# Block inverses without halves after the first, k and b scaled later on GpSimd, and two-batch score products

## The edit

The number of blocks inverted by halves goes from 3 to 1. In GpSimd's slot, `scale_kb` (k and b of a chunk multiplied by `winv_kb`, which DMA brings) moves from the middle of the block's substitution steps to behind them. Each score product used to be taken for one batch of a pair, with 64 weight columns and 32 moving columns, into 64 output partitions; now one matmul has all 128 weight columns (the k and b rows of both batches) and 64 moving columns (both batches), into 128 output partitions. Half of what it writes crosses the batches and is not read. The mask is applied by two operations of 64 partitions each, that pick each batch's own columns, in place of one of 128 partitions.

```diff
-    HALVES, HC = 3, C // 2
+    HALVES, HC = 1, C // 2
...
             if inverts and not first_ones:
                 solve(js[0:PER // 2])
-            if real(c + LEAD + 1):
-                if not first_ones:
-                    scale_a(c + LEAD + 1)
-                scale_kb(c + LEAD + 1)
+            if real(c + LEAD + 1) and not first_ones:
+                scale_a(c + LEAD + 1)
             if inverts and not first_ones:
                 solve(js[PER // 2:])
...
                 done()
+            if real(c + LEAD + 1):
+                scale_kb(c + LEAD + 1)
...
                     for i in range(BP):
-                        for o in range(2):
-                            for z in range(Z):
-                                col, b0 = (i * J + j) * C, j * T + (2 * i + o) * C
-                                ins = mm(ps[half(o), Y0 + z, col:col + C], kbt[part(z), i, j * T + 64 * o:j * T + 64 * o + 64], at[part(z), ca % LEAD, b0:b0 + C],
-                                         start=True, stop=True)
+                        for z in range(Z):
+                            col, b0 = (i * J + j) * 2 * C, j * T + 2 * i * C
+                            ins = mm(ps[:, Y0 + z, col:col + 2 * C], kbt[part(z), i, j * T:(j + 1) * T], at[part(z), ca % LEAD, b0:b0 + 2 * C],
+                                     start=True, stop=True)
...
-                        for o in range(2):
-                            for y in range(Y):
-                                col, b0 = (i * Q + q) * C, q * T + (2 * i + o) * C
-                                ins = mm(ps[half(o), X0 + y, col:col + C], vut[part(y), i, q * T + 64 * o:q * T + 64 * o + 64], rt[part(y), b0:b0 + C],
-                                         start=True, stop=True)
+                        for y in range(Y):
+                            col, b0 = (i * Q + q) * 2 * C, q * T + 2 * i * C
+                            ins = mm(ps[:, X0 + y, col:col + 2 * C], vut[part(y), i, q * T:(q + 1) * T], rt[part(y), b0:b0 + 2 * C],
+                                     start=True, stop=True)
...
+        def masked(dst, bank):
+
+            for o in range(2):
+                rows = slice(2 * C * o, 2 * C * (o + 1))
+                own = ps[rows, bank:bank + 2, 0:2 * H * C].rearrange("p z (m o t) -> p z m o t", o=2, t=C)[:, :, :, o]
+                ins = vec.tensor_tensor(dst[rows], own, mask[rows].unsqueeze(1).unsqueeze(1).to_broadcast([2 * C, 2, H, C]), ALU.mult)
+            return ins
...
-                vec.tensor_tensor(lkt[:, ca % LEAD], scores(Y0), masks, ALU.mult).then_inc(lkb_out, 1)
+                masked(lkt[:, ca % LEAD], Y0).then_inc(lkb_out, 1)
...
-                vec.tensor_tensor(svu[:], scores(X0), masks, ALU.mult).then_inc(svu_out, 1)
+                masked(svu[:], X0).then_inc(svu_out, 1)
```

More of the change, by code:

```diff
@@ L870, in _ @@
         vec = nc.vector
-        def scores(bank):
-            return ps[:, bank:bank + 2, 0:H * C].rearrange("p z (m t) -> p z m t", t=C)
-        masks = mask[:].unsqueeze(1).unsqueeze(1).to_broadcast([T, 2, H, C])
+        def masked(dst, bank):
[4 more added lines that the diff above has]
+            return ins
         def blocks(t):
```

## What the kernel has to compute

```python
for t in range(S):                      # per batch and head, S = 768
    y[:, :, t] = einsum('bhd,bhde->bhe', rt, state)
    Sa = einsum('bhde,bhe->bhd', state, at)
    state = state * wt[:, :, None, :] - einsum('bhd,bhe->bhde', Sa, bt) + einsum('bhd,bhe->bhde', vt, kt)
x = y.transpose(0, 2, 1, 3).reshape(3072, 320)
x = (1 / (1 + exp(-(x @ w_gate))) * (x @ w_val)) @ w_out          # 320 -> 1536 -> 320
h = x @ w_in                                                      # 320 -> 2048
out = (h * (1 / (1 + exp(-1.702 * h)))) @ w_out2                  # 2048 -> 320
```

## The kernel as it stood

| what | value |
| --- | --- |
| time, median of 3 runs | 1196.38 us (1195.56 to 1197.92) |
| profiled execution | 1200.74 us, span 1199.0 us |
| TensorE matmuls busy | 1098.1 us, 92% of the span |
| VectorE busy | 578.5 us, 48% |
| ScalarE busy | 437.1 us, 36% |
| GpSimd busy | 455.6 us, 38% |
| chain that ended last | TensorE 78%, issue 5%, VectorE 5%, ScalarE 3%, GpSimd 2% |
| mean granted TensorE clock | 0.944 of full speed |

### Profiler output for the unedited kernel

One profiled execution on the slowest core, in us unless ns is written; L12 is line 12 of the kernel. 1 busy time (PEld: TensorE's weight loads), 2 busy tenths in 40 slices (PEclk: granted clock), 3 DMA queues, 4 the chain that ended last, 5 costly groups with the idle time before them and its releaser, 6 DMA issues.

```text
span 1199.0 us, 41164 instructions
## 1 busy us (share of the span) xinstructions
PE 1098.1 (92%) x17964; PEld 913.5 (76%) x17964; DVE 578.5 (48%) x830; ACT 437.1 (36%) x738; POOL 455.6 (38%) x731
## 2 busy tenths in 40 slices
PE   3576767989989999999999999889999999999998
PEld 2465666767767777777777777677899999999997
DVE  7545557768545556554634333232434343434343
ACT  2432334445433344433443222143333333333332
POOL 3432139565757675758585500055101010010000
PEclk8666767999989999999999999999999999999999
DMA  6334324766677666666644453597201010100000
GB/s 98 60 61 76 54 48 125 206 161 191 178 186 193 164 160 176 163 159 175 188 135 127 133 177 117 163 329 254 76 1 49 1 48 0 48 0 22 0 22 22
DMA packets 207011, 136.25 MB, mean 114 GB/s; under 512 B 166016, under 2 KB 184192, under 8 KB 206848
## 3 DMA queue, kind: packets, MB, share of 16 engines
q1 hardware_dynamic: 194592, 126.33, 39.5%
q10 hardware_dynamic: 12256, 7.51, 2.3%
HBM read 107.61 MB, written 21.23 MB: 107 GB/s over the span
## 4 chain that ended last, share of the span: by engine, by line
PE 78%; issue 5%; DVE 5%; SPq 3%; ACT 3%; POOL 2%; DMA 2%; ACTq 1%; DVEq 0%; POOLq 0%
PE ps L457 6%; PE ps L446 6%; PE ps L1283 5%; PE ps L1282 5%; PE ps L1281 5%; PE ps L459 4%; PE ps L458 4%; PE ps L1301 4%; PE ps L1300 4%; PE ps L1302 4%; PE ps L503 2%; PE ps L460 2%; PE ps L591 2%; PE ps L461 2%; PE ps L505 2%
## 5 line engine op out<-in xcount | busy, mean ns | idle before, releaser
L187 POOL TENSOR_TENSOR ws<-ws,tmp 128x30 f32<-128x30 f32 (+5 forms) x270 | 160.2, 593 | 21.2
L184 POOL TENSOR_TENSOR tmp<-ws 128x30 f32<-128x30 f32 (+5 forms) x270 | 151.6, 562 | 20.0
L457 PE MATMUL ps<-x_a,gv 128*128 128x512 f32 x288 | 126.8, 440 | 19.6 <-DVE pair L887 11.2
L1363 DVE TENSOR_TENSOR g<-pair,ps 128x512 f32<-128x512 f32 x96 | 66.0, 688 | 134.3 <-ACT pair L1342 134.3
L1118 POOL CAST x_a<-x_in 128x1536 f32 (+1 forms) x6 | 8.8, 1470 | 320.0 <-PE ps L1304 190.4
L1283 PE MATMUL ps<-wo_hi,gv 128*128 128x320 f32 x384 | 118.7, 309 | 0.0
L1282 PE MATMUL ps<-wo_lo,gv 128*128 128x320 f32 x384 | 118.5, 309 | 0.0
L1281 PE MATMUL ps<-wo_hi,gv 128*128 128x320 f32 x384 | 118.2, 308 | 0.0
L459 PE MATMUL ps<-x_a,gv 128*128 128x512 f32 x288 | 115.4, 401 | 0.0
L458 PE MATMUL ps<-x_l,gv 128*128 128x512 f32 x288 | 114.9, 399 | 0.0
L1342 ACT ACTIVATE pair<-ps 128x512 f32<-128x512 f32 x96 | 57.5, 599 | 147.5 <-PE ps L1304 147.5
(11 more groups left out here) (144 smaller groups left out, 2355.4 us busy)
## 6 DMA issues: line engine op xcount, KB each, us to landing
gv<-gv_t SPq DMA_DIRECT2D x60, 768.0 KB, 5.7
wo<-wo_t SPq DMA_DIRECT2D x60, 320.0 KB, 3.4
gv_t<-gv SPq DMA_DIRECT2D x12, 768.0 KB, 4.5
winv_kb<-winv SPq DMA_DIRECT2D x120, 40.0 KB, 2.6
nat_w<-w_dram SPq DMA_DIRECT2D x96, 40.0 KB, 2.3
nat_v<-v_dram SPq DMA_DIRECT2D x192, 20.0 KB, 1.9
nat_r<-r_dram SPq DMA_DIRECT2D x192, 20.0 KB, 3.0
wo_t<-wo SPq DMA_DIRECT2D x12, 320.0 KB, 5.1
```

The lines of the kernel that those rows point to most:

```text
L184: engine.tensor_tensor(tmp[:, 0:below, 0:j], ws[:, j + 1:C, j:j + 1].to_broadcast([T, below, j]), ws[:, j:j + 1, 0:j].to_broadcast([T, bel ...
L187: engine.tensor_tensor(ws[:, j + 1:C, 0:j], ws[:, j + 1:C, 0:j], tmp[:, 0:below, 0:j], ALU.add).then_inc(step, 1)
L457: mm(out, hi[:, cols], x_a[:, at0, m], start=m == 0, stop=False)
```

## A guess before measuring

TensorE alone was taken to bound the kernel from slot 5 on, with joining of halves, VectorE and issue gaps in slots 0 to 4. Terms -13 - 9 + 6 - 1 = -17 us gave 1179 us, range 1162 to 1200 us.

## Timing with the edit

New time over old: 1.0053, so slower.

The changed kernel takes 1206.93 us (median of 12 runs), the kernel before 1199.74 us in its 12 runs. The ratio is 1.0053, with a 95% interval of 1.0029 to 1.0077: slower by 0.5%. Single runs spread over 10.6 us before and 8.9 us after, so the ratio says more than any one pair of times. The profiled execution of the changed kernel has a span of 1207.6 us, 8.6 us over that of before.

The account below looks back on a forecast made before the run.

Parts of the forecast that it names:

- Score products: 48 products, all on the path: 32 passes of 54 ns, two at a time, 0.87 us instead of 1.06 us; 9 us gained.
- strongest way to end slower: Full-width passes of the two row halves do not overlap: 1.74 us a product, 33 us more, kernel at about 1221 us.
- The chance of 0.10: Chance given to the changed kernel being slower by over 0.2%, against 0.85 for faster by over 0.2%.
- all 48 products lie on the path: Saving 0.19 us in each of 48 score products counts in full, 9 us.
- fewer instructions: Fewer instructions to issue give back perhaps 1 us.
- Halves: Slots 1 and 3 lose the joining of halves, credited 6.5 us each; 13 us gained.
- The longer inversion on GpSimd: GpSimd makes 30 steps instead of 14, about 37 us with scaling of a; inverse just in time against two slots.
- Masks: Two operations of about 0.69 us, 0.65 us more; hidden in full slots, exposed some nine times in slots -4 to 4: 6 us lost.
- Later scaling of k and b: Takes a wait out of GpSimd's steps, which are off the path: nothing gained.

## Afterwards

### Why the prediction was wrong

I forecast 1179 us, and the kernel took 1206.93 us, slower than the 1199.74 us before. The main cause is the step on the score products: a merged product took 1.93 us, where I forecast 0.87 us and the old one took 1.06 us. With the old products and their one mask put back, and all else as changed, the kernel took 1176.28 us. (A pass below is one matmul record of the trace; a score product has 64 before, for 32 matmuls in the code, and 32 after, for 16.)

**Score products: forecast 9 us gained, measured the whole loss.** I took the rate of a pass from its moving columns (54 ns for 64 columns, from the 109 ns of a 128-column transposing pass) and let two run at once on the two row halves, 0.87 us a product. The trace has 1.93 us, 60 ns a pass. The kernel before with the wide products and their masks alone ran at 1.0192 of its time (1.0152 to 1.0232), and the changed kernel with the old products put back at 0.9819 (0.9782 to 0.9857). Two things were wrong in the step. First, the cost of such a short pass is not its moving columns: with 32 instead of 64 of them under the same 128 weight columns a product took 1.91 us; with 64 weight columns and 64 moving columns it took 1.09 to 1.14 us. Second, the overlap that I read from 17 ns a pass was put down to the array in general and carried over to full-width passes. The old order alternates column halves as well as row halves; reordered so that 32 passes in a row share a column half, the same old passes took 1.78 us instead of 1.06 us. A full-width pass fills both column halves, so it has no other column half to alternate with.

Put per pass, in the full slots (granted clock 1.00): 17 ns with 64 weight columns and column halves alternating, 28 ns with 64 weight columns in one column half, 60 ns with 128. The last two stand to each other about as the widths do. That fits weight loads queueing within a column half; that the load is what queues is argued from these numbers, not shown by an event in the trace. The Trainium skill, "TensorE: Matmul & The Clock Gate", section "Part 2: What happens when you issue a matmul", says that the timing of a weight load scales with the column count and not with the rows; the 60 ns at 128 columns and 28 ns at 64 agree with the first half of that, and as both had 40 rows, no run here bears on the second. The Trainium skill, "TensorEngine Tiling (Array Packing)", section "Tiling Modes", lists two tiles of 64 rows by 128 columns and lets different tiles load and multiply in parallel; here two such row halves alternate and write different banks, and the 27 ns a pass that I had from their working in parallel did not come: it was 60 ns. Whether they overlap in part is not shown, as no run kept full-width passes in one row half.

My sentence on the strongest way to end slower said that row halves do not overlap at full width, with 1.74 us a product and the kernel at 1221 us. The product measured 1.93 us. That the two are near is luck in part: the 1.74 us were worked out from 64 moving columns, and with 32 of them the product still took 1.91 us. The chance of 0.10 was too low: the only evidence for overlap was a rate measured with two kinds of alternation at once.

**Where the 0.87 us were paid.** I held that all 48 products lie on the path. 48 x 0.87 us would be 42 us, but the loss was about 23 to 34 us (1.0192 of the kernel before with the wide products alone; 34.0 us between the profiled spans of the changed kernel with wide and with old products). The 34.0 us, by stretches:

| stretch | products | 0.87 us each | seen |
| --- | --- | --- | --- |
| ahead of slot 0 | 4 | 3.5 | 8.0 |
| slots 0 to 4 | 10 | 8.7 | 1.0 |
| slots 5 to 7 | 6 | 5.2 | 4.4 |
| slots 8 to 18 | 22 | 19.1 | 15.4 |
| slot 19 to the end | 6 | 5.2 | 5.2 |

The last four slots have one product each, as no chunk is left to prepare. Slots 8 to 18 in the windows of the trace, with the old products and with the wide ones (from and to, length, then TensorE's busy time; all in us):

```profile
260.44:589.86 329.42, 322.53 (x6986) 256.15 (x6985) 179.86 (x253) 135.86 (x225) 228.21 (x368) 1.00 0.66 174
...
273.80:618.66 344.86, 340.69 (x6282) 274.54 (x6282) 197.31 (x276) 135.04 (x225) 223.19 (x372) 1.00 0.63 163
```

TensorE's busy time grew by 18.2 us, near the 19.1 us, while its idle time fell from 6.9 us to 4.2 us. So the slower products were paid almost in full, and a part went into time in which TensorE had waited.

Slots 0 to 4, which hold no tiles of the gated layer, hardly paid. They are where the chain has many issue gaps; its summary for the first 220 us reads before,

```profile
by line: issue 18.5%; PE ps L446 11.8%; PE ps L521 4.3%; PE ps L635 4.3%; PE ps L582 3.9%; DVE winv L1000 3.9%; ACT kbt L819 3.7%; PE ps L565 3.6%; PE ps L708 3.5%; PE ps L591 3.4%; PE ps L684 3.1%; PE ps L574 2.6%; PE ps L697 2.4%; PE ps L
```

in the kernel before with wide products alone,

```profile
by line: PE ps L446 12.5%; issue 12.1%; PE ps L634 10.7%; PE ps L682 5.1%; PE ps L521 4.7%; ACT kbt L817 4.2%; PE ps L582 3.9%; DVE winv L1001 3.9%; PE ps L565 3.3%; PE ps L591 3.3%; PE ps L706 3.2%; PE ps L574 2.9%; PE ps L532 2.3%; ACT lc
```

and in the kernel before with its own 64 passes a product in the slower order,

```profile
by line: issue 14.0%; PE ps L446 12.0%; PE ps L635 7.7%; PE ps L684 5.0%; ACT kbt L819 4.6%; PE ps L521 4.4%; PE ps L582 3.9%; DVE winv L1000 3.9%; PE ps L565 3.6%; PE ps L708 3.5%; PE ps L591 3.4%; PE ps L574 2.6%; PE ps L532 2.4%; PE ps L
```

Of 220 us that is 41 us of issue gaps, 27 us with the wide products, and 31 us with the reordered ones, which are slower (1.78 us) but as many. So 10 of the 14 us went without one pass fewer, where the products only took longer; at most the other 4 us can be put down to fewer instructions, for which I had 1 us. What ends an issue gap is not shown in the trace.

**Ahead of slot 0.** This stretch is 9.7 us longer. The four products there, in the timeline of TensorE of the changed kernel:

```profile
21.15 3.68 PE L634 MATMUL ps<-at,kbt 40*128 40x64 f32 x32 [1.10 <-ACT kbt L817]
33.62 2.00 PE L634 MATMUL ps<-at,kbt 40*128 40x64 f32 x32 [1.10 <-ACT kbt L817]
49.32 3.68 PE L634 MATMUL ps<-at,kbt 40*128 40x64 f32 x32 [1.10 <-ACT kbt L817]
61.95 3.68 PE L634 MATMUL ps<-at,kbt 40*128 40x64 f32 x32 [1.10 <-ACT kbt L817]
```

The windows of the first three show the granted clock (after the busy times):

```profile
21.00:25.00 4.00, 3.68 (x32) 3.49 (x32) 0.13 (x1) 0.72 (x2) 0.00 (x0) 1.00 0.57 82
33.00:36.00 3.00, 2.00 (x32) 1.86 (x32) 0.34 (x1) 1.29 (x2) 0.00 (x0) 0.94 0.36 54
49.00:53.00 4.00, 3.68 (x32) 3.49 (x32) 0.00 (x0) 0.99 (x2) 3.29 (x10) 0.50 0.32 47
```

In the window at 0.50, the level of 1.2 GHz, a wide product took 3.68 us, in the one near full clock (2.4 GHz) 2.00 us. The first product took 3.68 us too, though its window reads 1.00, so for that one the granted clock does not explain the time, and its cause stays open. Before, the four took 1.13, 1.14, 1.14 and 1.93 us, 5.3 us in all against 13.0 us. I had priced them at full clock only. These 7.7 us and four more masks of 0.7 us are 10.5 us, about what the stretch grew by.

**Halves: forecast 13 us gained, measured more.** The mechanism was right and the term too small. With the number of halved blocks taken to 1 and nothing else, the kernel ran at 0.9823 of its time (0.9764 to 0.9881), about 21 us less. In its trace slots 1 and 3 took 19.6 and 21.6 us, against 30.5 and 28.5 us before, together about 18 us less. I had taken slot 1 as 28.1 us from the row at 85.45 us. That row is the second part of the slot's first matmul group; 23 of its passes start at 82.93 us and slot 2 starts at 113.45 us, so slot 1 was 30.5 us long. I had also credited about 6.5 us for each of the two slots alike, from slot 1 alone. The joining, two groups of 128 short passes a block, also brings issue gaps: TensorE's idle time put down to issue in slots 0 to 4 was 23.7 us before and 13.5 us with the halves gone. Slots 5 to 7, which join nothing, were 7.8 us shorter as well; but they were 6.5 us shorter too in the kernel before with its products' passes reordered, which joins three blocks, so that is not put down to the halves.

**The longer inversion on GpSimd: right that it is in time.** I gave it 37 us with the scaling of a. In the changed kernel:

```profile
73.01 0.15 POOL L403 MEMSET ws<- 128x32 f32 x1 [16.90 <-DVE ws L1063]
...
111.83 0.25 POOL L187 TENSOR_TENSOR ws<-ws,tmp 128x30 f32<-128x30 f32 x1
```

The timeline of GpSimd shows block 1 from 73.01 to 112.1 us, 39 us. VectorE transposes the result at 113.0 us without a wait, for use in slot 2, whose first matmul starts at 113.0 us too, and TensorE waits for no inverse in that slot.

**Masks: forecast 6 us lost.** Each pair of masks costs 1.39 us against 0.69 us, as forecast. No run changes the masks alone. With 64 weight columns a matmul and still two masks the kernel was 0.27% slower than with the old products and one mask, about 3 us, with overlapping intervals. TensorE's waits for the mask of the products with r, in slots 0 to 4 (63.05 to 169.03 us and 64.20 to 171.52 us of these two traces: us in total, times, longest), point the same way, the kernel with one mask first:

```profile
PE ps L708 <- DVE svu L1055: 2.1, 1, 2.1
...
PE ps L708 <- DVE svu L877: 5.2, 4, 3.6
```

That is 3.1 us more. The term had the right sign; ahead of slot 0 the masks are not separated from the clock, so its size as a whole is not resolved.

**Later scaling of k and b: forecast nothing, none resolved.** With it the ratio was 0.9819 (0.9782 to 0.9857), without it 0.9823 (0.9764 to 0.9881), so an effect of some us either way stays possible.

### What to carry to other kernels

Merging small matmuls to have fewer and wider passes is no gain in itself. On passes as short as these, count the weight columns and look at which column halves neighbouring passes use: the old quarter-array passes took 17 ns each in their order and 28 ns in another, and a merged one of twice the width cost 60 ns. In stretches where TensorE has gaps anyway, a slower product can vanish in them, so a gap that shrinks is no proof that fewer instructions helped. Before a measured rate of overlapping passes is carried to a new shape, ask which alternation gave it, and test that by reordering the loops, which changes nothing else. A change of several parts is worth taking apart even when its total is small: here a gain of 1.8% was hidden under a loss of 1.9%.

### What the runs showed of the hardware

- With K = 40 rows and 32 to 64 moving float32 columns, a product's time hardly depended on the moving columns: 1.91 us against 1.93 us under 128 weight columns, and 1.06 us against 1.09 to 1.14 us under 64.
- The order of passes alone changed a product from 1.06 us to 1.78 us, with the same shapes, operands and banks.
- A wide product took 3.68 us at a granted clock of 0.50 and 2.00 us near full clock; one more took 3.68 us where the trace reads 1.00.
- Issue gaps in the chain of the first 220 us fell from 41 us to 31 us when the products took longer at an unchanged number of passes (one run).
- A mask on 64 partitions took as long as on 128, 0.69 us for 512 elements a partition.
